# The last product of two chained layers, recast as seven block products

**Trace summary.** How to read it: one execution, slowest core, us unless ns; L and a number is a source line. 1 busy time by engine, 2 the same in 40 slices (tenths; PEclk the granted TensorE clock), 3 DMA queues, 4 the chain that set the end, 5 groups by cost and what they waited for, 6 DMA issues and landing times. The chain is left out here.

```text
span 1042.4 us, 19176 instructions
## 1 busy us (share of the span) xinstructions
PE 1020.8 (98%) x6054; PEld 949.1 (91%) x6054; DVE 620.9 (60%) x1321; ACT 598.7 (57%) x1342; POOL 531.8 (51%) x506
## 2 busy tenths in 40 slices
PE   7999999999999999999999999999999999999998
PEld 5888888887999999999999999999999988888886
DVE  6888888887976554545598777745232352222221
ACT  5888888898655353443475656666554743223331
POOL 7778778898587875868723322472341830000000
PEclk9999999999899999999999999999999999999999
DMA  6322322220114645364967666334534554344441
GB/s 175 72 48 57 71 64 50 63 48 1 59 51 147 199 158 180 133 219 169 346 203 223 215 188 189 106 121 147 191 132 148 193 179 129 100 121 129 128 127 63
DMA packets 151126, 139.21 MB, mean 134 GB/s; under 512 B 69264, under 2 KB 145040, under 8 KB 150928
## 3 DMA queue, kind: packets, MB, share of 16 engines
q1 hardware_dynamic: 147408, 133.35, 41.2%
q10 hardware_dynamic: 3648, 4.98, 1.5%
HBM read 86.38 MB, written 51.90 MB: 133 GB/s over the span
## 5 line engine op out<-in xcount | busy, mean ns | idle before, releaser
L733 PE MATMUL psum<-xop,wop 128*128 128x384 f32 x840 | 282.4, 336 | 2.3 <-DVE v_ring L1316 1.2
L735 PE MATMUL psum<-xop,wop 128*128 128x384 f32 x840 | 281.6, 335 | 0.0
L734 PE MATMUL psum<-xop,wop 128*128 128x384 f32 x840 | 281.5, 335 | 0.0
L733 PEld LDWEIGHTS psum<-xop,wop 128*128 128x128 f32 x840 | 158.5, 189 | 4.4 <-issue 1.9
L734 PEld LDWEIGHTS psum<-xop,wop 128*128 128x128 f32 x840 | 158.5, 189 | 0.0
L735 PEld LDWEIGHTS psum<-xop,wop 128*128 128x128 f32 x840 | 158.4, 189 | 0.0
L1230 DVE TENSOR_TENSOR hh<-hs,hh 128x384 fp32r<-128x384 f32 x96 | 57.3, 599 | 140.1 <-ACT hh L1599 140.1
L1853 POOL TENSOR_TENSOR wop<-wst,wop 128x512 fp32r<-128x512 f32 x60 | 84.9, 1431 | 87.2 <-ACT wop L1498 87.1
L1599 ACT CAST hh<-hs 128x384 fp32r<-128x384 f32 x96 | 49.1, 513 | 124.9 <-PE psum L735 120.0
L733 PE MATMUL psum<-wo,hh 128*128 128x512 f32 x288 | 112.1, 389 | 0.6 <-DVE hh L1230 0.6
L734 PE MATMUL psum<-wo,hh 128*128 128x512 f32 x288 | 112.1, 389 | 0.0
(11 more groups left out here) (167 smaller groups left out, 2225.8 us busy)
## 6 DMA issues: line engine op xcount, KB each, us to landing
hid<-v_ring SPq DMA_DIRECT2D x216, 192.0 KB, 2.0
hs<-hid SPq DMA_DIRECT2D x180, 192.0 KB, 2.4
hs_more<-hid SPq DMA_DIRECT2D x42, 192.0 KB, 2.5
wst<-in_moe_w_in_dram SPq DMA_DIRECT2D x20, 256.0 KB, 3.8
out_dram<-yo ACTq DMA_DIRECT2D x18, 256.0 KB, 3.1
q_in<-in_q_dram SPq DMA_DIRECT2D x32, 128.0 KB, 2.4
v_in<-in_v_dram SPq DMA_DIRECT2D x32, 128.0 KB, 2.3
wo_raw<-in_moe_w_out_dram SPq DMA_DIRECT2D x16, 256.0 KB, 3.3
```

Of the source, the lines that this page charges most:

```text
L733: nc.tensor.matmul(dst, ah, bh, start=start, stop=False, skip_group_check=True)
L734: nc.tensor.matmul(dst, ah, bl, start=False, stop=False, skip_group_check=True)
L735: return nc.tensor.matmul(dst, al, bh, start=False, stop=stop, skip_group_check=True)
```

**Starting point.**

| stretch, us | what runs | PE busy | DVE busy | ACT busy | POOL busy | DMA share |
|---|---|---|---|---|---|---|
| 0 to 286 | attention and lead-in | 272.67 | 246.96 | 232.06 | 224.93 | 0.27 |
| 286 to 545 | units of layer one | 257.01 | 151.97 | 124.37 | 184.32 | 0.52 |
| 545 to 674 | second product of layer one | 128.56 | 101.99 | 79.07 | 36.41 | 0.62 |
| 674 to 760 | units of layer two, first half | 85.55 | 38.08 | 53.59 | 37.65 | 0.44 |
| 760 to 846 | units of layer two, second half | 85.64 | 28.49 | 51.86 | 45.90 | 0.46 |
| 866 to 1000 | the last product, its middle | 134.00 | 36.50 | 39.71 | 0.00 | 0.42 |
| 1038 to 1042.4 | the last stores | 0.00 | 0.00 | 1.51 | 0.00 | 0.48 |

**Task.**

```python
x = attention(q, k, v, M_prev, z_prev, beta)     # local + memory part, 2304 tokens x 512

def _moe_ref(x, w_gate, w_val, w_out):           # layer one: 512 -> 1536 -> 512
    g = x @ w_gate
    silu = g * (1.0 / (1.0 + np.exp(-g)))
    val = x @ w_val
    return (silu * val @ w_out).astype(np.float32)

def _moe2_ref(x, w_in, w_out):                   # layer two: 512 -> 2048 -> 512
    h = x @ w_in
    g = h * (1.0 / (1.0 + np.exp(-1.702 * h)))
    return (g @ w_out).astype(np.float32)
```

**Modification.** The last product too is made in seven block products. The token halves, the hidden halves and the 512 output columns in two halves form the blocks. For each of three groups of 768 tokens there are seven steps, each over eight operands of 128 x 384; an operand is stationary in three slices of 128 tokens, and 256 weight columns move, so a step writes 768 columns of PSUM (`wide`). That makes 3 x 7 x 8 x 3 x 3 = 1512 matmuls of 256 columns in place of 864 of 512.

The hidden tiles' sums (four for each unit and row of tiles, 96 in all) are made while the units of layer two run: 56 on GpSimd, 28 on VectorE, and 12 for three units' tiles later, on GpSimd, from tiles fetched back from HBM. The sums of `w_out`'s blocks are made on GpSimd during layer one, in three chunks of four, and stored to HBM. Loads of the seven weight operands (1 MB each), their splits, ScalarE's copies of three steps out of PSUM and VectorE's four combinations for a group replace the old loads, splits and ScalarE's copies of the output. SyncE now issues the output's stores.

```diff
+PAIRS2 = 8
+OPS2 = 3 * OPS * PAIRS2
...
-    hid2 = nc.dram_tensor("hid2", [F2, P, B * S], F32, kind="Internal").ap()
+    w3_sums = nc.dram_tensor("w3_sums", [4, P, PAIRS2, 2 * P], F32, kind="Internal").ap()
+    hid2 = nc.dram_tensor("hid2", [3, OPS, PAIRS2, P, HB], F32, kind="Internal").ap()
...
-        wo_0 = at("wo_0", 0, [P, 10, 2, DM], F32R)
-        wo_1 = at("wo_1", 43008, [P, 6, 2, DM], F32R)
+        w3 = [at(f"w3_{st}", W3_AT[st], [P, PAIRS2, 2 * P]) for st in range(OPS)]
+        w3_h = [at(f"w3h_{st}", W3H_AT[st], [P, PAIRS2, 2 * P], F32R) for st in range(OPS)]
+        w3_l = [at(f"w3l_{st}", W3_AT[st], [P, PAIRS2, 2 * P], F32R) for st in range(OPS)]
...
+        CODES = ((1, 0, 3, (b0, b1, b2, b0)), (1, 3, 3, tuple(code_a[b][:] for b in range(3)) + (b1,)),
+                 (2, 0, 3, (b0, b1, b2, b0)), (2, 3, 3, (b0, b1, b2, b0)),
+                 (2, 6, 2, tuple(code_s[b][:] for b in range(4))))
...
+        LATE3 = [(N1 + 1, 1), (N1 + 2, 1), (N1 + 3, 1)]
+        POOL_SUMS = ([(n, 0) for n in range(N1, N - 2)]
+                     + [(n, r) for n in (N - 2, N - 1) for r in range(2)])
+        DVE_SUMS = [(N1, 1)] + [(n, 1) for n in range(N1 + 4, N - 2)]
...
+            def load_op3(o):
+                g, st, i = operand_of(o)
+                sp.wait_ge(*stored3(UNIT_OF[NJ1 + i // 2, g], i % 2, st))
+                if o == OPS1:
+                    sp.wait_ge(late3_stored, 16 * 4 * len(LATE3))
+                sp.wait_ge(hh_lo, o - HS1 + 1)
+                sp.dma_start(hs1(o), hid2[g, st, i]).then_inc(hs1_in[o % HS1], 16)
...
-            def second_out(m):
-
-                c, f, _ = tile_of(m)
-                pe.wait_ge(hh_lo, OPS1 + m + 1)
-                if c == 0:
-                    pe.wait_ge(wo_lo, f + 1)
-                w = wo_place(f)
-                for t in range(3):
-                    if f == 0:
-                        if c == 0 and t == 0:
-                            pe.wait_ge(s_taken, 6 * N)
-                        elif c == 0 and t == 2:
-                            pe.wait_ge(c_made, 8 * (N - 1) + 1)
-                        elif c == 1 and t == 0:
-                            pe.wait_ge(c_made, 8 * (N - 1) + 6)
-                        elif c >= 2:
-                            pe.wait_ge(o_read, 3 * (c - 2) + t + 1)
-                    bank = (2 if c % 2 == 0 else 5) + t
-                    col = slice(t * P, (t + 1) * P)
-                    last = three(psum[:, bank * BANK:(bank + 1) * BANK],
-                                 hh[:, m % HS_RING, 0, col], hh[:, m % HS_RING, 1, col],
-                                 w[:, 0], w[:, 1], f == 0, f == F2 - 1)
-                last.then_inc(f_done, 1)
...
+            def second_out(g):
+
+                for st, (bank, start) in enumerate(STEPS2):
+                    for i in range(PAIRS2):
+                        o = operand3(g, st, i)
+                        pe.wait_ge(hh_lo, o + 1)
+                        if g == 0 and i % 2 == 0:
+                            pe.wait_ge(w3_lo, 4 * st + i // 2 + 1)
+                        if i == 0:
+                            out_room(g, st)
+                        for t in range(3):
+                            col = slice(t * P, (t + 1) * P)
+
+                            last = three(wide(bank)[:, 2 * P * t:2 * P * (t + 1)],
+                                         hh[:, o % HH1, 0, col], hh[:, o % HH1, 1, col],
+                                         w3_h[st][:, i], w3_l[st][:, i],
+                                         start and i == 0 and t != 1, i == PAIRS2 - 1)
+                            if (g, st, i) == (2, OPS - 1, PAIRS2 - 1):
+                                last.then_inc(o_last, 1)
...
+            def t3_sum(n, r, k):
+
+                a, b, c, d, e, _ = tile_slots(n, r)
+                if k == 0:
+                    dve.wait_ge(act_done, tile(n, 3, r) + 1)
+                    for done, count in t1_waits(n, r):
+                        dve.wait_ge(done, count)
+                    to, plus, minus = e, d, a
+                elif k == 1:
+                    dve.wait_ge(*stored3(n, r, B11))
+                    dve.wait_ge(*t3_made(n, r, 1))
+                    to, plus, minus = a, b, e
+                elif k == 2:
+                    dve.wait_ge(*t3_made(n, r, 1))
+                    to, plus, minus = d, b, d
+                else:
+                    dve.wait_ge(*stored3(n, r, B21))
+                    dve.wait_ge(*t3_made(n, r, 2))
+                    to, plus, minus = c, a, c
+                nc.vector.tensor_tensor(tile_at(to), tile_at(plus), tile_at(minus), ALU.subtract
+                                        ).then_inc(t3_dve, 1)
+
...
+            def second_out(g):
+
+                for st in range(OPS):
+                    for i in range(PAIRS2):
+                        if operand3(g, st, i) >= OPS1 + HH1:
+                            hh_lo1_op(operand3(g, st, i))
+                        if g == 0 and 4 * st + i // 2 + W3_LO_FIRST < 4 * OPS and i % 2:
+                            w3_lo_op(*divmod(4 * st + i // 2 + W3_LO_FIRST, 4))
+                        if i == 4:
+                            if st == 0 and g:
+                                c3(g - 1, 3)
+                            elif st >= 4:
+                                c3(g, st - 4)
...
+            def second_out(g):
+
+                for st in range(OPS):
+                    for i in range(PAIRS2):
+                        if operand3(g, st, i) >= OPS1 + HH1:
+                            hh_hi1_op(operand3(g, st, i))
+                        if g == 0 and 4 * st + i // 2 + 8 < 4 * OPS and i % 2 == 0:
+                            w3_hi_op(*divmod(4 * st + i // 2 + 8, 4))
+                        if i == 4 and st in (1, 3, 5):
...
+            t_last(3)
             t_sums(4)
-            encode_w(NJ1 + 2)
+            t_last(4)
+            encode_beside3(NJ1 + 2)
             t_sums(5)
-            encode_w(NJ1 + 3)
-            encode_w(NJ1 + 4)
-            for t in range(4):
-                wo_lo_op(t)
-            encode_w(NJ1 + 5)
-            for t in range(4, F2):
-                wo_lo_op(t)
+            t3_sums(N1 + 1)
+            t_last(5)
+            t3_sums(N1 + 2)
+            encode_beside3(NJ1 + 3)
+            t3_sums(N1 + 4)
+            late3_sums(0)
+            t3_sums(N1 + 5)
+            encode_beside3(NJ1 + 4)
+            late3_sums(1)
+            t3_sums(N1 + 7)
+            t3_sums(N1 + 8)
+            late3_sums(2)
+            encode_beside3(NJ1 + 5)
+            t3_sums(N - 2, 0)
+            t3_sums(N - 2, 1)
+            pool.wait_ge(*step_end3(1, 0))
+            t3_sums(N - 1, 0)
+            pool.wait_ge(*step_end3(1, 1))
+            t3_sums(N - 1, 1)
 
 
 # ---- launch: one core; inputs and outputs as the reference has them ----
```

More of the change, by code:

```diff
@@ L56 @@
 HS_RING = 4
-B2_TILES = 96
 PAIRS1 = 6
@@ new lines, in tile_slots, with tile_at @@
+        def tile_slots(n, r):
+            if n == N1:
+                return [8 + 5 * r + k for k in range(5)] + [None]
+            if (n, r) in LATE3:
+                return [6, 7, 6, 7, None, None]
+            first = N1 + 4 if r else N1 + 1
+            found = [18, 19, 20, 21, 6, 7] if r else [0, 1, 2, 3, 4, 5]
+            for _ in range(n - first):
+                a, b, c, d, e, f = found
+                found = [f, e, a, b, d, c]
+            return found
+        def tile_at(slot):
+            if slot < 8:
+                return v_ring[:, slot]
+            return first_tiles[:, slot - 8] if slot < 18 else tail_tiles[:, slot - 18]
@@ new lines, in tile_place, with stored3 @@
+        def tile_place(n, r, st):
+            return tile_slots(n, r)[SLOT_OF[st]]
+        TILE_STORES = collections.Counter()
+        TILE_STORED = {}
+        for n in range(N1, N):
+            for r in range(2):
+                for st in RAW if (n, r) in LATE3 else (B11, B22, B21) + SUMS:
+                    slot = tile_place(n, r, st)
+                    TILE_STORES[slot] += 1
+                    TILE_STORED[n, r, st] = slot, 16 * TILE_STORES[slot]
+        def stored3(n, r, st):
+            if (n, r) in LATE3 and st in SUMS:
+                return late3_stored, 16 * 4 * (LATE3.index((n, r)) + 1)
+            slot, count = TILE_STORED[n, r, st]
+            return tile_stored[slot], count
@@ new lines, in t3_made, with place_waits @@
+        def t3_made(n, r, k):
+            if (n, r) in POOL_SUMS:
+                return t3_pool, 4 * POOL_SUMS.index((n, r)) + k
+            return t3_dve, 4 * DVE_SUMS.index((n, r)) + k
+        def place_waits(n, q, r):
+            if n == N1:
+                return ()
+            if (n, r) in LATE3:
+                if n > N1 + 1:
+                    return (stored3(n - 1, r, RAW[q + 2 if q < 2 else q]) if q < 2
+                            else stored3(n, r, RAW[q - 2])),
+                return (stored3(n, r, RAW[q - 2]),) if q >= 2 else ()
```

(154 more changed lines are left out.)

353 lines of the change are left out of this document (220 added, 133 removed), and 4 rows, old and new, of the table CODE_STORES.

**After the run.** New time over old: 1.0031, so close to no change.

The kernel after took 1047.79 us (median of 8 runs, 1046.20 to 1049.65), the one before 1044.86 us (8 runs, 1042.62 to 1045.66) beside it. The ratio is 1.0031 with a 95% interval of 1.0022 to 1.0041: slower by about 3 us, where 13 us less were forecast. The profiled execution of the kernel after took 1049.57 us, with a span of 1047.8 us.

What follows compares the result with a forecast made beforehand. TensorE was taken to bound the kernel from the units on, by matmul count times start-to-start distance. The sum was 1045.15 - 15.3 + 2.3, about 1032.1 us; predicted 1032 us, range 1028.5 to 1040.

Steps and rivals of the forecast that it cites:

- The matmuls: Last product: 1512 matmuls of 256 columns at 0.12 us, 181.4 us in place of 196.7, so 15.3 us go.
- the named rival: Last product: weight loads or VectorE's splits hold matmuls at 0.135 us, 204 us; sums delay weights 3 us; about 1055 us; slower at 0.06.
- I allow 1 to 2 us of new waits: Units of both layers: GpSimd's added sums share one queue with weight splits the next unit needs, costing 1 to 2 us.
- 22 us were forecast for the sums: Layer one, GpSimd: three chunks of weight sums, by two sums of 384 columns for 768, about 22 us.
- Another 1 us: First group of the last product: VectorE needs 1.03 us of TensorE's 1.08 us per operand, nearly full; 1 us allowed.

**Why the prediction was wrong.**

The forecast was 1032 us (1028.5 to 1040); the kernel took 1047.79 us in place of 1044.86, a ratio of 1.0031 (1.0022 to 1.0041).

**The main cause.** In layer one GpSimd now also adds up the blocks of `w_out`, 12 sums and 21.5 us of work in the one queue that also splits the next unit's weights and makes the hidden tiles' sums. These come later, so their stores are issued later, ring slots come free later, VectorE's combination into them comes later and TensorE finds its PSUM bank full. With these sums made over 8 columns of 256 and every transfer kept, the kernel took 1039.2 us, 8.6 us less; with sums, loads and stores left out it took 1038.9 us. So GpSimd's working time is the cause. The transfers alone cost next to nothing, but with the sums at full width they lengthen the delay: with the stores cut to a sixteenth, 4.1 us came back. In the longest wait two stores of late tile sums took 7.16 and 10.56 us to land beside them.

**The matmuls: right.** 1512 matmuls of 256 columns at 0.12 us were forecast as 181.4 us, against 196.7 for the 864 of 512 columns. From 920 to 1040 us the kernel after has 1003 of them in 120 us:

```profile
920.00:1040.00 120.00, 120.00 (x1003) 120.00 (x1002) 72.27 (x119) 60.05 (x116) 9.50 (x8) 1.00 0.71 221
```

That is 0.1196 us each, without a wait. The weight loads and VectorE did not hold them, so the named rival with 0.135 us a matmul and 204 us for the product did not come. That rival also had the sums delay the weights, by 3 us. The queue was the right one, but what came late was something else, as the next step shows.

**"I allow 1 to 2 us of new waits" for the units: the step that failed.** Both the size and the path were wrong. The size of the work itself was right: 22 us were forecast for the sums, and they took 21.5. The forecast held that both stages have room for the added work, and allowed 1 to 2 us because the sums share a queue with the weight splits that the next unit needs. Units of layer one took 7.6 us longer, those of layer two 7.3 us, together 14.9.

The path first. From 280 us to the end TensorE waited only 0.3 us for a weight split of GpSimd. It waited 9.4 us for VectorE's combinations, which empty PSUM; the longest of them waited for the stores of tile sums that GpSimd had made late. The forecast had no term for this path.

Then the size. The room was judged by the stage's busy share: GpSimd was busy 184 of 259 us in layer one before, and 208 after, so in the mean the work did fit. But a chunk of three sums takes 5.7 us at one place in the queue, and ahead of the longest wait five sums took 8.0 us in a row. A unit lasts 14.5 us (84 matmuls 0.173 us apart), and its splits and tile sums are made beside the unit ahead of it. With the sums at full width the tile sums started at 471.6 us and TensorE stood for 1.8 us; with the sums narrow they started at 465 us and it did not stand. The kernel before had three sums of the same size behind the unit's splits and tile sums, with 3.0 us of idle time after them, and TensorE's next wait of over 0.2 us was one of 0.39 us, 28 us after them. That another place would have cured the kernel after is not shown: no run moved the sums.

**A wait that costs twice.** After the longest wait, of 3.67 us at 520 us, TensorE's matmuls came 0.32 us apart in place of 0.173 for 3.2 us, at a granted clock of 0.51, some 1.5 us more. About a microsecond after the end of the wait of 1.80 us at 473 us the same happened for 3.2 us (granted clock 0.50), another 1.6 us. So some 3 of the 7.6 us that layer one lost are the clock's. The forecast had no such term.

**Layer two's units.** With three of four tile sums made narrow they took 2.5 us less, and the time moved by 1.2 us, hardly more than its uncertainty. The larger part lay in the last two units, where VectorE's low parts of `w_out`, which themselves wait for ScalarE, stood ahead of the combinations. The forecast put this load into the last product alone and missed that part of it lies in the units. Nor had it a term for VectorE's 28 tile sums there, 26 us of work. Moving these low parts behind the combinations took 4.8 us out of the units and put 4.8 us into the last product; the kernel took 1049.6 us. With the weight sums out, the tile sums narrow and the low parts left out, these units took 176.2 us, as before the change, and the kernel 1033.95 us. So by the medians the sums of `w_out` with their transfers cost 8.9 us, the tile sums and low parts together another 4.9, and what is left lies 1.9 us above the forecast. How the 4.9 us divide between tile sums and low parts is not shown.

**"Another 1 us" in the first group: mis-sized, and for another reason.** The allowance was for VectorE, forecast to be busy 1.03 of 1.08 us for each operand (its 0.75 us for a low part of a weight is given as two thirds of 1.05 us, which is 0.70; the median of the kernel after is 0.69 us). The last product took 185.3 us, 3.9 over the 181.4 of its matmuls. VectorE waited there itself, for ScalarE's high parts and these for loads: at the worst place an operand's load took 8.2 us to land, with a DMA share of 0.92 from 858 to 880 us. Even with VectorE's low parts of `w_out` left out (and the sums beside the units left out or narrow) the product took 187.1 us, and TensorE's waits there led back to operands' loads of 7.5 and 7.6 us. So the operands' fetch is the limit at its start. The forecast had no term for the fetch, nor for the 7 MB of weights and the tile sums' stores that are moved at the same time. That their number of bytes makes the loads slow was not tried by a run.

**The sum.** By the profiled executions the last product gave 11.6 us, the units took 14.9 us, the lead-in, which varies so much from one execution to the next, 2.1 us: 5.4 us more, the difference of the spans 1042.4 and 1047.8. By the medians it is 2.9 us; the profiled execution of the kernel after was among its slowest.

The Trainium skill bears on the size of the main cause: GPSIMD Engine Reference, "3.1 Elementwise — side-by-side cycle accounting", puts an operation with two inputs on GpSimd at about twice VectorE's time. The trace agrees for the shortest records: a tile sum of 384 columns took 1.0 us on GpSimd and 0.55 us on VectorE. In the mean VectorE's 28 took 0.93 us, so the factor did not hold throughout. The Trainium skill (TensorE: Matmul & The Clock Gate, "Back-to-back issue gap") has N / 2.4 GHz + 2.5 ns as the gap of an isolated matmul at the full clock; an estimate by it is 109 ns for 256 columns. Here matmuls in a long run are 119.6 ns apart, each with a weight load of its own; the measurement decides.

**What to carry to other kernels.**

An engine's idle share says whether added work fits in a stage, not whether it fits at a place. In a queue that is worked through in order, a block of new work delays what stands behind it by up to its full length, less what the engine would have been idle there. Compare that length with how long the next consumer can do without the result, and follow each late result to all its consumers, for here it was not the weights but a buffer that came late. Where an operation frees a buffer or a PSUM bank for the bounding engine, nothing that can wait should stand ahead of it. A recast that lowers the arithmetic is worth its matmuls' count times their distance from start to start, and its sums, stores and fetches must be placed one by one; where a wait is removed, look at what the engines reach earlier: here it was loads that took 8 us to land.

**What the runs showed of the hardware beyond that.**

- A matmul of 256 columns with a fresh weight load costs 0.1196 us in long runs, one of 512 columns 0.2277 us: half the columns cost 53% of the time. An eighth less arithmetic became 7.8% less time (181.4 against 196.7 us).
- Stores of 192 KB landed in 2.9 us in the median of the kernel after and in 7.16 and 10.56 us one after the other at 505 to 524 us, with a DMA share of 1.03; the slowest loads of the same size took 7.5 to 8.2 us at the start of the last product, in the kernel after and in two of its variants.
- How long PE had stood did not settle whether its clock fell. In the kernel after the granted clock was at its lower level after waits of 3.67 us (0.51) and 1.80 us (0.50), and with VectorE's low parts moved behind the combinations after one of 3.4 us (0.50). But after one of 2.08 us at 843 us in the kernel after it was 1.00 and the matmuls came 0.17 to 0.18 us apart as before. With the weight sums stored in small the same wait of 2.08 us, at 836 us, was followed by 0.50. A wait of 2.5 to 2.6 us at the start of layer one left the clock at 1.00 in two variants (weight sums narrow; low parts moved), and in a third (small stores) it was 0.50 after it. Nor did the fall come at once: behind the wait of 1.80 us the matmuls came 0.18 us apart for 1.2 us first. Each such stretch cost 1.3 to 2.3 us.
